# Layer 2's weight sums and parts: made anew in every pair from raw reads, with no copy in DRAM

### What is the reference?

```
x = attn(r, k, v, w, u)      # linear attention: B=4, H=8, S=768, D=48 -> 3072 tokens x 384
h = x @ w_in1;  x = (h * sigmoid(1.702 h)) @ w_out1       # 384 -> 2048 -> 384
h = x @ w_in2;  out = (h * tanh(softplus(h))) @ w_out2    # 384 -> 2048 -> 384
```

### What was edited?

`park` goes, and with it the splitting and storing beside layer 1. Every pair reads the raw blocks of `w_in2` and `w_out2` again, one triple ahead; GpSimd makes the sums (15 operations of 128x128 a triple), ScalarE the high parts (five rows and on average about three ring slots of 128x384 a triple), VectorE the low parts. The sums of the activations stay operations of 256 columns. The parts of the first triple are made in the last tile of layer 1. The products find their blocks in rows of another order (`ROWS`), and wait for each row. GpSimd, before:

and after:

```diff
+            def triple_sums(q):
+                pool.wait_ge(w_raw_in, 96 * (q + 1))
+                n = made_before(q)
+                w, g = (lambda i: w_raw(q, i)), (lambda f, k: w_given(q, f, k))
+                place_free(q, 0)
+                combine(w(4), g(1, 0), g(1, 2), ALU.add)
+                combine(w(7), g(2, 1), g(2, 0), ALU.subtract)
+                combine(w(8), w(4), g(2, 2), ALU.add, n + 1)
...
+                combine(w(11), w(11), g(1, 1), ALU.subtract, n + 13)
...
+            for q in range(PAIRS * TRIPLES):
+                p, j = divmod(q, TRIPLES)
+                more = p + 1 < PAIRS
+                if j == TRIPLES - 1 and more:
+                    last_sums(p + 1, 10, 13)
+                    single_sums(p + 1)
+                if q + 1 < PAIRS * TRIPLES:
+                    triple_sums(q + 1)
+                if j == TRIPLES - 1 and more:
+                    last_sums(p + 1, 13, FACTORS)
+                if j == TRIPLES - 3 and more:
+                    wide_sums(p + 1)
+                if j == TRIPLES - 2 and more:
+                    for r in IN_TURN[0:5]:
+                        factor_lo(p + 1, r)
+                if j == TRIPLES - 1 and more:
+                    for r in IN_TURN[5:]:
+                        factor_lo(p + 1, r)
```

The sync engine's loads, ScalarE, VectorE and TensorE in layer 2:

```diff
@@ sync engine
+                if q == 0:
+                    sp.wait_ge(g_used, BASE[TILES])
+                elif q + 1 < PAIRS * TRIPLES:
+                    sp.wait_ge(x_ready, x_count(*divmod(q - 1, TRIPLES), len(X_CHAIN) - 1))
+                    sp.wait_ge(w_made, made_through(q, 4))
+                if j == TRIPLES - 1 and p + 1 < PAIRS:
+                    load_single(p + 1)
+                if q + 1 < PAIRS * TRIPLES:
+                    load_triple(q + 1)
@@ scalar engine, triple_of
+                if early:
+                    for r in IN_TURN[0:2]:
+                        factor_hi(p + 1, r)
                 x_first(q, 1, 2)
+                if early:
+                    for r in IN_TURN[2:4]:
+                        factor_hi(p + 1, r)
                 x_first(q, 2, 4)
                 y_first(q, 2, 1)
+                if early:
+                    factor_hi(p + 1, IN_TURN[4])
                 if more:
                     factor_hi(p + 1, 5)
+                    single_high_w(p + 1)
                 y_first(q, 3, 5)
                 gate_x(q, 0, 3)
-                if j == TRIPLES - 2 and p + 1 < PAIRS:
-                    for r in IN_TURN[0:3]:
-                        factor_hi(p + 1, r)
-                if more:
-                    for r in IN_TURN[6:10]:
-                        factor_hi(p + 1, r)
+                if follows:
+                    row_high(q + 1, 2)
+                    row_high(q + 1, 0)
+                    row_high(q + 1, 1)
+                for m in range(there, until - 1):
+                    ring_high(m)
                 gate_x(q, 1, 5)
...
                 gate_x(q, 5, 8)
...
+                if follows:
+                    row_high(q + 1, 3)
+                    row_high(q + 1, 4)
+                if until > there:
+                    ring_high(until - 1)
+                if more:
+                    for r in IN_TURN[6:]:
                         factor_hi(p + 1, r)
@@ vector engine, triple_of
+                if q:
+                    row_low(q, 3)
+                    row_low(q, 4)
+                    if ring_through(q - 1) > (ring_through(q - 2) if q > 1 else 3):
+                        ring_low(ring_through(q - 1))
...
                 low(unit_of(q, 3))
+                if j == TRIPLES - 1 and p + 1 < PAIRS:
+                    single_low_w(p + 1)
+                if q + 1 < PAIRS * TRIPLES:
+                    row_low(q + 1, 2)
+                    row_low(q + 1, 0)
+                for m in range((ring_through(q - 1) if q else 3) + (2 if p and j == 0 else 1), ring_through(q)):
+                    ring_low(m)
                 dve.wait_ge(x_ready, x_count(p, j, 8))
                 dve.wait_ge(y_read, y_count(p, j, 3))
                 rest_of(q, 5, x_sum, x_read)
                 low(unit_of(q, 4))
+                if q + 1 < PAIRS * TRIPLES:
+                    row_low(q + 1, 1)
                 low(unit_of(q, 5))
@@ tensor engine
-                pe.wait_ge(triple_in[q % 2], 32 * (q // 2 + 1))
+                c = [n for n in range(5) if i in ROWS[n]][0]
+                pe.wait_ge(w_lo, rows_before(*divmod(q, TRIPLES)) + (2, 0, 1, 3, 4).index(c) + 1)
```

More of the change, by code:

```diff
@@ L48 @@
 TILES = NT
-PAIRS = NT // 2
+PAIRS = 3
 TRIPLES = NF // 3
@@ L212, in mlp_rwkv_program @@
         triple = [hi_1[:, 0:5 * WIDE], hi_2[:, 0:5 * WIDE]]
-        single = lo_1[:, 0:2 * WIDE]
+        triple_raw = [hi_1_raw[:, 0:5 * WIDE], hi_2_raw[:, 0:5 * WIDE]]
+        single, single_raw = lo_1[:, 0:2 * WIDE], lo_1_raw[:, 0:2 * WIDE]
         ring = [lo_1[:, (2 + e) * WIDE:(3 + e) * WIDE] for e in range(RING)]
+        ring_raw = [lo_1_raw[:, (2 + e) * WIDE:(3 + e) * WIDE] for e in range(RING)]
+        LAST = 5 * WIDE + 4 * TT
+        w_first = mid[:, (TILES - 1) * KD * TT:TILES * KD * TT]
+        w_parts = (arena[:, 17 * TT:17 * TT + DM], hi_1_raw[:, LAST:LAST + 2 * P], hi_2_raw[:, LAST:LAST + P], hi_2_raw[:, LAST + P:LAST + 2 * P])
         x_places = [[view[:, (2 * i + lo) * TT:(2 * i + lo + 1) * TT] for view, lo in ((arena_late, 0), (arena_late, 1), (arena, 1))] for i in range(8)]
@@ L225, in mlp_rwkv_program @@
         g_high = [g_hi[:, 0], g_hi[:, 1], g_lo[:, 0]]
[L227 to L231, removed]
         def bank(name):
@@ L304, in mlp_rwkv_program @@
         stored = sem("stored")
[L305 to L310, removed]
+        w_raw_in = sem("w_raw_in")
         single_in = sem("single_in")
-        triple_in = [sem(f"triple_in{i}") for i in range(2)]
         ring_in = [sem(f"ring_in{e}") for e in range(RING)]
+        w_made = sem("w_made")
+        w_hi = sem("w_hi")
+        w_lo = sem("w_lo")
+        ring_hi = sem("ring_hi")
+        ring_lo = sem("ring_lo")
         t_sum = sem("t_sum")
@@ L438, in unit @@
             return UNITS[tile_of(g)][g - BASE[tile_of(g)]]
[L440 to L495, removed]
@@ L497, in w_block, with w_row @@
         def w_block(row, lo, place):
             return row[:, lo * DM + place * P:lo * DM + (place + 1) * P]
+        def w_row(q, c, of=None):
+            return (of or triple)[q % 2][:, c * WIDE:(c + 1) * WIDE]
         def w_factor(q, i, lo):
-            c = [n for n in range(5) if i in BESIDE[n]][0]
-            return w_block(triple[q % 2][:, c * WIDE:(c + 1) * WIDE], lo, BESIDE[c].index(i))
+            c = [n for n in range(5) if i in ROWS[n]][0]
+            return w_block(w_row(q, c), lo, ROWS[c].index(i))
@@ new lines, in w_raw, with w_given @@
+        def w_raw(q, i):
+            c = [n for n in range(5) if i in ROWS[n]][0]
+            return w_block(w_row(q, c, triple_raw), 1, ROWS[c].index(i))
+        def w_given(q, f, k):
+            if (f, k) in ((2, 1), (2, 2)):
+                return w_raw(q, 9 if k == 1 else 2)
+            if q == 0:
+                return w_first[:, (3 * f + k) * P:(3 * f + k + 1) * P]
+            return {0: w_parts[0][:, k * P:(k + 1) * P], 1: w_parts[1][:, k % 2 * P:(k % 2 + 1) * P] if k < 2 else w_parts[2], 2: w_parts[3]}[f]
@@ L506, in x_place, with rows_before, made_before, made_through @@
+        def rows_before(p, j):
+            return (2 + 5 * TRIPLES) * p + 2 + 5 * j
+        def made_before(q):
+            p, j = divmod(q, TRIPLES)
+            return (2 + 15 * TRIPLES) * p + 2 + 15 * j
+        def made_through(q, c):
+            return made_before(q) + (4, 7, 15, 10, 15)[c]
+        def ring_index(m):
+            p, k = divmod(m, NF)
+            return LAYER_OF[p], k - 1 if k else LEFT
         def x_place(p, r):
@@ L655, in load_chunk @@
[L655 to L687, removed]
+            def load_single(p):
+                sp.dma_start(single_raw[:, DM:WIDE], wts_d[LAYER_OF[p], LEFT, :, 0, :]).then_inc(single_in, 16)
+            def load_triple(q):
+                p, j = divmod(q, TRIPLES)
+                of = wts_d[LAYER_OF[p], 3 * j:3 * j + 3, :, 0, :]
+                sp.dma_start(w_row(q, 2, triple_raw)[:, DM:DM + 2 * P], of[2, :, P:3 * P]).then_inc(w_raw_in, 16)
+                sp.dma_start(w_row(q, 2, triple_raw)[:, DM + 2 * P:DM + 3 * P], of[1, :, P:2 * P]).then_inc(w_raw_in, 16)
+                if q == 0:
+                    sp.dma_start(w_first[:, 0:DM], of[0]).then_inc(w_raw_in, 16)
+                    sp.dma_start(w_first[:, DM:2 * DM], of[1]).then_inc(w_raw_in, 16)
+                    sp.dma_start(w_first[:, 2 * DM:2 * DM + P], of[2, :, 0:P]).then_inc(w_raw_in, 32)
+                else:
+                    sp.dma_start(w_parts[1], of[1, :, 0:2 * P]).then_inc(w_raw_in, 16)
+                    sp.dma_start(w_parts[2], of[1, :, 2 * P:3 * P]).then_inc(w_raw_in, 16)
+                    sp.dma_start(w_parts[3], of[2, :, 0:P]).then_inc(w_raw_in, 16)
```

(186 more changed lines are left out.)

102 lines of the change are left out of this document (32 added, 70 removed).

### Where does the old version spend its time?

How to read it: one execution, slowest core, us unless ns; L and a number is a source line. 1 busy time by engine, 2 the same in 40 slices (tenths; PEclk the granted TensorE clock), 3 DMA queues, 4 the chain that set the end, 5 groups by cost and what they waited for, 6 DMA issues and landing times.

```text
span 830.1 us, 16220 instructions
## 1 busy us (share of the span) xinstructions
PE 821.5 (99%) x6343; PEld 685.4 (83%) x6343; DVE 379.9 (46%) x639; ACT 368.6 (44%) x677; POOL 316.6 (38%) x397
## 2 busy tenths in 40 slices
PE   7999999999999999999999999999999999999998
PEld 6999888888888888888888888888888888888886
DVE  7755344534544453451111244455444456544445
ACT  4644233343334334332543444566354466444543
POOL 5888537444553622220961410037800057100000
PEclk9999999999999999999999999999999999999999
DMA  9564435645654565541134053443464434344301
GB/s 264 177 214 125 119 121 156 179 156 156 188 167 143 151 194 169 172 132 52 38 115 171 19 178 128 152 150 115 144 220 152 144 126 173 129 153 146 140 20 76
DMA packets 65741, 118.77 MB, mean 143 GB/s; under 512 B 8161, under 2 KB 38242, under 8 KB 65666
## 3 DMA queue, kind: packets, MB, share of 16 engines
q1 hardware_dynamic: 65328, 117.62, 43.9%
q10 hardware_dynamic: 338, 0.12, 0.1%
HBM read 88.02 MB, written 21.63 MB: 132 GB/s over the span
## 4 chain that ended last, share of the span: by engine, by line
PE 98%; DVE 1%; DMA 0%; issue 0%; ACT 0%; POOL 0%; DVEq 0%; POOLq 0%
PE h L1836 24%; PE acc L1864 24%; PE h L1911 20%; PE acc L1986 12%; PE pair L1986 8%; PE a_bank L1986 4%; PE pair L1753 1%; PE pair L1724 1%; PE a_bank L1667 1%; PE a_bank L1766 1%; PE a_bank L1690 0%; PE pair L1667 0%; PE pair L1766 0%; PE h L1690 0%; PE acc L2001 0%; PE a_bank L1776 0%
## 5 line engine op out<-in xcount | busy, mean ns | idle before, releaser
L1836 PE MATMUL h<-xs,win_hi 128*128 128x512 f32 (+1 forms) x636 | 173.0, 374 | 0.0
L1509 DVE TENSOR_TENSOR g_lo<-h,g_hi 128x512 fp32r<-128x512 f32 (+1 forms) x106 | 67.9, 640 | 218.3 <-ACT g_hi L1129 218.3
L1572 DVE TENSOR_TENSOR xs_raw<-xs_raw,h 128x512 f32<-128x512 f32 x120 | 79.7, 685 | 133.9 <-PE h L1911 132.3
L1836 PEld LDWEIGHTS h<-xs,win_hi 128*128 128x128 f32 x636 | 112.8, 188 | 21.0
L1129 ACT ACTIVATE g_hi<-h 128x512 fp32r<-128x512 f32 (+1 forms) x106 | 59.2, 558 | 123.8 <-PE acc L1864 123.2
L1125 ACT ACTIVATE h<-h 128x512 f32<-128x512 f32 (+1 forms) x106 | 57.5, 543 | 96.1 <-PE h L1836 96.1
L850 POOL TENSOR_TENSOR arena<-arena 112x512 f32<-112x512 f32 x40 | 53.8, 1368 | 114.5 <-DMA arena<-in_rk 112.3
L1864 PE MATMUL acc<-g_hi,wout_lo 128*128 128x512 f32 (+1 forms) x318 | 84.8, 369 | 0.0
L1864 PE MATMUL acc<-g_lo,wout_hi 128*128 128x512 f32 (+1 forms) x318 | 84.8, 369 | 0.0
L1864 PE MATMUL acc<-g_hi,wout_hi 128*128 128x512 f32 (+1 forms) x318 | 84.8, 369 | 0.0
L1243 ACT ACTIVATE xs_raw<-h 128x512 f32<-128x512 f32 x82 | 49.0, 598 | 79.4 <-PE h L1911 77.0
(11 more groups left out here) (215 smaller groups left out, 1422.6 us busy)
## 6 DMA issues: line engine op xcount, KB each, us to landing
win_lo<-park SPq DMA_DIRECT2D x48, 384.0 KB, 3.2
park<-mid SPq DMA_DIRECT2D x43, 384.0 KB, 2.7
win_hi<-park SPq DMA_DIRECT2D x8, 1152.0 KB, 5.4
arena<-in_rk SPq DMA_DIRECT2D x46, 192.0 KB, 3.5
wout_hi<-park SPq DMA_DIRECT2D x7, 1152.0 KB, 5.3
mid<-in_wts SPq DMA_DIRECT2D x16, 384.0 KB, 6.7
win_hi<-park SPq DMA_DIRECT2D x8, 768.0 KB, 6.9
xs<-xt SPq DMA_DIRECT2D x118, 48.0 KB, 2.0
```

The lines of the kernel that those rows point to most:

```text
L1509: dve.tensor_tensor(g_lo[:, g % 2, cols], h_cols(g), f32(g_hi[:, g % 2, cols]), ALU.subtract).then_inc(glo_done, 1)
L1572: dve.tensor_tensor(to, to, bank, op).then_inc(read, 1)
L1836: ins = pe.matmul(hb, w[:, f, kd, :], x_part(lo, par, kd)[:, c0:c1], start=i + kd == 0, stop=i == 2 and kd == KD - 1)
```

### What were the times without the change?

| | before |
|---|---|
| time, median of 3 | 832.03 us (831.97 to 832.48) |
| profiled execution: its own time, its span | 831.93 us, 830.1 us |
| TensorE busy | 821.5 us, 99% of the span, granted clock 1.00 |
| VectorE, ScalarE, GpSimd busy | 379.9, 368.6, 316.6 us |
| chain that ended last | PE 98%, DVE 1% |
| HBM read, written | 88.02 MB, 21.63 MB |
| transfers park to win_lo, win_hi, wout_hi and mid to park | 48 of 384 KB; 8 of 1152 and 8 of 768 KB; 7 of 1152 KB; 43 of 384 KB |

### What was expected?

TensorE, busy 99% of the span at full clock, was taken as the bound. About 1.5 us lost at each of two boundaries, 3 us or a little less, gave 832.0 + 2.3 = 834.3 us, range 831.3 to 841.0.

### What happened to the run time?

Change in run time: +1.4%.

After the change the kernel took 843.68 us (median, 842.73 to 843.97), the kernel before beside it 832.0 us: a ratio of 1.0135, 95% interval 1.0123 to 1.0147. It is slower by 11.7 us. The profiled execution took 842.73 us, its span is 840.8 us, 10.7 us more than before's 830.1.

What follows compares the result with a forecast made beforehand.

Steps and rivals of the forecast that it cites:

- Nothing is gained in layer 1 or from the smaller reads: Layer 1 and reads: dropping splitting, stores and reads frees engines and queues TensorE does not wait for; nothing gained.
- Inside a triple the added work fits into 3.2 us of slack: Layer 2 triples: VectorE's four added operations, at most 2.7 us, mostly fit ahead of its last x bank read.
- It is tight where pairs meet, because the low parts of the next pair's activation sums come late: Last triple of a pair: GpSimd's low parts resume from about 583, costing about 1.5 us at each of two boundaries.
- ScalarE makes nine high parts only at the end: Last triple of a pair: ScalarE makes nine high parts, 0.55 us each, only after all gates and weight rows.
- GpSimd's 7.3 us of sums: Layer 2: 15 weight sums of 0.484 us a triple; in a pair's last triple they precede GpSimd's low parts.

### Why the prediction had the direction and missed the size

The prediction was 834.3 us, 2.3 us added, with a range up to 841.0; measured were 843.68 us, 11.7 us added. The main cause: VectorE's new subtractions, the low parts of layer 2's weights, in a place where the next engines wait for VectorE and GpSimd works beside it. With them cut to 4 columns and GpSimd's and ScalarE's new work and the order kept, the kernel took 833.02 us, 1.0 us over the kernel before. The step that failed is the price of this work: it was taken to fit into VectorE's slack at the duration that it has alone, and was left out at the pair boundaries.

- *Nothing is gained in layer 1 or from the smaller reads*: right. Layer 2 began at 467.56 us against 467.54, with 119 MB of transfers cut to 64 MB.
- *Inside a triple the added work fits into 3.2 us of slack*: this step was mis-sized where GpSimd works beside it. The four operations ahead of VectorE's last read of the x bank, the result bank that TensorE needs next, were put at 2.7 us at most. That holds with GpSimd idle, and not while GpSimd makes the activation sums of the next pair. The kernel after, VectorE, in the second triple of the first pair (GpSimd idle) and in the third (GpSimd busy):

```profile
508.11 1.02 DVE L1347 TENSOR_TENSOR win_hi<-win_hi_raw,win_hi 128x384 fp32r<-128x384 f32 x2
509.05 1.02 DVE L1336 TENSOR_TENSOR win_lo<-win_lo_raw,win_lo 128x384 fp32r<-128x384 f32 x2
...
531.18 2.11 DVE L1347 TENSOR_TENSOR wout_hi<-wout_hi_raw,wout_hi 128x384 fp32r<-128x384 f32 x2
533.21 2.11 DVE L1336 TENSOR_TENSOR win_lo<-win_lo_raw,win_lo 128x384 fp32r<-128x384 f32 x2
535.25 0.68 DVE L1549 TENSOR_TENSOR g_lo_raw<-h,g_lo_raw 128x512 f32<-128x512 f32 x1
```

  From the start of the first to the start of the read, 1.88 us for the four become 4.07 us; the read comes at 535.25, and TensorE waits. The third and fourth triples of the first two pairs lost 0.5 to 0.8 us each, 2.6 us together, where the sum had none. The change itself brought GpSimd there: before, it worked 16 operations of activation sums off around the start of a pair (in the second pair from 587.12 to 599.43) and idled in the third triple; after, the same 16 operations stand behind weight sums, from 520.75 to 534.90 in the first pair's third triple. The two lines are of the kernel before and the kernel after. No run put these sums back to the start of a pair.

```profile
587.12 5.11 POOL L1008 TENSOR_TENSOR win_hi_raw<-mid 128x256 f32<-128x256 f32 x6 [0.26 <-POOL xt_late L1054]
...
520.75 4.24 POOL L916 TENSOR_TENSOR win_hi_raw<-mid 128x256 f32<-128x256 f32 x6
```

  The Trainium skill, "SBUF — State Buffer", section "Who interferes with whom", says that a VectorE instruction with two inputs in SBUF contends with a GpSimd instruction that reads SBUF. The trace agrees: two of these subtractions go from 1.02 to 2.11 us, while the read of the x bank, which has one input in PSUM, stays at 0.68 us.
- *It is tight where pairs meet, because the low parts of the next pair's activation sums come late*: right, and the right wait. The prediction had GpSimd go on with these low parts at 583 us, the fifth there at 590.5, the eighth at 594.8, and 1.5 us lost at a boundary, with 2.3 us for both in the sum. Measured were 585.19, 594.02 and 598.18, and losses of 3.88 and 4.13 us. Two things were missing. ScalarE's list of high parts stands behind the triple's sixth gate, and that gate waits for VectorE, whose six weight operations (577.56 to 581.34) put off its last read of the x bank. With the read put first, and the weight operations behind it, the read came at 577.28, 4.1 us earlier (0.9 us of it because less had been lost until then), and the boundaries lost 1.84 and 1.86 us. And GpSimd's pace was taken from a stretch where VectorE had little to do: 1.44 us a factor (the low part of one activation sum) was 1.73 to 1.88 us for the five beside VectorE, and with the weights' low parts cut to 4 columns 1.42 to 1.43 us again for the same five. Counted from TensorE's steps, which were 1.6 us late by then, GpSimd went on only 0.6 us later than predicted. That was luck: the prediction gave GpSimd's sums and ScalarE's list as the reasons, and with both kept and the weights' low parts cut, GpSimd went on at 581.52 and the boundaries lost 0.34 and 0.36 us.
- *ScalarE makes nine high parts only at the end*: true, and by itself free. That order alone, put into the kernel before, took 831.72 us, a ratio of 0.9997 (0.9987 to 1.0006).
- *GpSimd's 7.3 us of sums* were counted as a part of the delay. They were not what it waited for: with the sums cut to 4 columns GpSimd idled 10.02 us for ScalarE instead of 5.93 and the kernel still took 837.72 us. But 6.0 of the 11.7 us went with them, so they are a second cause, which overlaps with the first. At the boundary the traces show how: with the sums cut GpSimd was idle while VectorE made its six weight parts, and these took 2.68 us up to the read (577.28 to 579.96); with the sums a low part of GpSimd, from 577.00 to 579.25, ran beside the first of them, and they took 3.78 us.
- The clock was not in the sum. Behind the wait of 2.39 us at the third pair the granted clock fell, and TensorE ran some seven matmuls at 1.2 in place of 2.4 GHz (0.43 us from start to start in place of 0.23). A window of the kernel after: length, busy time and count of PE, PEld, DVE, ACT and POOL, the granted clock, DMA share and GB/s.

```profile
721.00:726.00 5.00, 4.92 (x17) 3.64 (x16) 0.69 (x1) 1.19 (x2) 5.00 (x9) 0.77 0.00 0
```

  The timeline of the kernel after, TensorE, just before:

```profile
720.05 1.62 PE L1899 MATMUL h<-wout_lo,win_hi 128*128 128x512 f32 x3 [2.39 <-issue]
```

  Three matmuls take 1.62 us there, 0.93 us at 594.12 behind a wait as long without a fall of the clock. By the starts of the matmuls this cost about 1.5 us, and the waits behind it were about 1.2 us shorter in turn than at the second pair, so this triple came out only 0.25 us longer.

Moving single steps moved a part of the loss: with four of ScalarE's high parts earlier the kernel took 838.74 us, with VectorE's read first 836.84 us, with both 841.76 us. In each, the waits that the edit aimed at were shorter or gone, and what was left stood where VectorE and GpSimd ran together. What stays open is how the roughly 10 us divide between VectorE's plain added time and the stretching by GpSimd: with the weights' low parts cut both went, and with the weight sums cut GpSimd's activation sums and their low parts still ran beside VectorE.

### What carries over to other kernels?

Before moving elementwise work onto an engine that is half idle, look in the timeline for the moments at which TensorE or the next engine waits for that engine's reads, and count the new operations ahead of each such read, not against the triple's total. Take the duration of a VectorE operation from a stretch in which GpSimd is as busy as it will be: two 128x384 subtractions took 1.02 us with GpSimd idle and 2.11 us beside it, and GpSimd's own low part of one activation sum went from 1.44 to as much as 1.88 us. And a delay is followed to its first engine before it is mended: here the wait was for GpSimd, GpSimd's was for ScalarE, ScalarE's for VectorE, and an edit in the middle of that chain (ScalarE's high parts earlier, 838.74 us) moved a part of the loss elsewhere.

### What was not expected of the hardware?

How VectorE and GpSimd take turns differed between executions of nearly the same program. The same 128x512 subtraction of the third triple took 0.68 us in the kernel before, with GpSimd idle; 1.19 us in the kernel after; and 2.62 us in the run with four high parts moved, whose instructions up to there are the same:

```profile
524.37 2.62 DVE L1542 TENSOR_TENSOR xs<-xs_raw,g_lo 128x512 fp32r<-128x512 f32 x1
...
527.74 0.93 PE L1902 MATMUL h<-arena_late,win_hi 128*128 128x512 f32 x3 [1.12 <-DVE xs_raw L1552]
```

This held up the read of the x bank behind it, and TensorE waited 1.12 us in a triple that the edit had not touched. It is one execution of each kernel, but not a single case: with GpSimd's weight sums cut to 4 columns, a subtraction of this kind took 2.57 us a triple later. So a plan with half a microsecond of slack beside a busy GpSimd is no plan.
